# Queries, keys and values laid out on the host per group of 64 queries, in a chunked attention with two MLPs

## The diff under test

The host builds three arrays with one block per group: the queries transposed, with the two heads of a pair on separate halves of the partitions and zeros between them; the memory keys and the window of 88 keys, transposed; and the values of the same window, with the memory values first. The kernel loads each block straight into the buffer that the matmuls read, three groups deep. Stage T is gone from the lists of all engines, with its PSUM copies on ScalarE, and the remaining 12 or 18 stages of a run are dealt over the same 32 chunks. All loads of a group are now issued together two groups ahead; before, the values came one group ahead.

```diff
@@ stage_order
-    order = [("T", 0), ("S", 0), ("T", 1), ("S", 1)]
+    order = [("S", 0), ("S", 1)]
     for i in range(groups - 2):
-        order += [("A", i), ("V", i), ("T", i + 2), ("S", i + 2)]
+        order += [("A", i), ("V", i), ("S", i + 2)]
     return order + [("A", groups - 2), ("V", groups - 2), ("A", groups - 1), ("V", groups - 1)]
...
-ALONE_TENSOR = steps("T0 S0 T1 S1 T2 T3 A0 S2 V0 A1 S3 V1 A2 V2 A3 V3")
-ALONE_SCALAR = steps("T0 T1 E0 T2 E1 A0 T3 E2 V0 A1 A2 E3 V1 V2 A3 V3")
+ALONE_TENSOR = steps("S0 S1 A0 S2 V0 A1 S3 V1 A2 V2 A3 V3")
+ALONE_SCALAR = steps("E0 E1 A0 E2 V0 A1 E3 V1 A2 V2 A3 V3")
@@ attention_mlp_mlp
-        q_raw = sb("q_raw", [P, RAW_RING, H * D])
-        k_raw = sb("k_raw", [P, K_RING, H * D])
-        k_prefix = sb("k_prefix", [PREFIX, H * D])
-        v_raw = sb("v_raw", [KEYS, RAW_RING, H * D])
-        q_T = sb("q_T", [P, PAIRS, P])
-        k_T = sb("k_T", [P, PAIRS, KEYS])
+        q_T = sb("q_T", [P, ATT_RING, PAIRS * P])
+        k_T = sb("k_T", [P, ATT_RING, PAIRS * KEYS])
+        v_win = sb("v_win", [KEYS, ATT_RING, H * D])
@@ block.sync (load_q, load_k, load_prefix and load_v are gone)
+            def load_group(b, i12, ahead):
+                G, slot = b * GPS + i12, i12 % ATT_RING
...
+                if ahead:
+                    sp.wait_ge(scored, G + 1 - ATT_RING)
+                sp.dma_start(q_T[:, slot, :], q_src).then_inc(qk_loaded[slot], 16)
+                sp.dma_start(k_T[:, slot, :], k_src).then_inc(qk_loaded[slot], 16)
+                if ahead:
+                    sp.wait_ge(mixed, G + 1 - ATT_RING)
+                sp.dma_start(v_win[:, slot, :], v_src).then_inc(v_loaded[slot], 16)
 
             def load_ahead(b, first, groups, last=False):
                 for i in range(first, first + groups):
...
+                    if i + 2 < GPS:
+                        load_group(b, i + 2, True)
+                    elif not last:
+                        load_group(b + 1, i + 2 - GPS, True)
...
+            load_group(0, 0, False)
+            load_group(0, 1, False)
             load_piece(0, 0)
+            load_group(0, 2, False)
             load_piece(0, 1)
             load_piece(0, 2)
             for c in range(3, NC):
                 load_piece(0, c)
...
+                if c in (3, 6, 8):
+                    load_group(0, (3, 6, 8).index(c) + 3, True)
                 if c in (14, 18, 22, 26):
                     load_ahead(0, FIRST_GPB + (c - 14) // 4, 1)
@@ block.tensor, stage
-                if what == "T":
-                    if i12 == 0:
-                        for p in range(PAIRS):
-                            nc.tensor.transpose(ps_a[:, p * PREFIX:(p + 1) * PREFIX], k_prefix[:, p * P:(p + 1) * P],
-                                                ident[0:PREFIX, 0:PREFIX])
...
-                        last = nc.tensor.transpose(turned_ps[:, p * QT:(p + 1) * QT],
-                                                   k_raw[rows, i12 // 2 % K_RING, p * P:(p + 1) * P], ident[rows, rows])
...
-                        last = nc.tensor.transpose(turned_ps[:, (PAIRS + p) * QT:(PAIRS + p + 1) * QT],
-                                                   q_raw[rows, i12 // 2 % RAW_RING, p * P:(p + 1) * P],
-                                                   ident[rows, rows])
...
-                elif what == "S":
-                    pe.wait_ge(k_T_ready, G + 1)
-                    pe.wait_ge(q_T_ready, 2 * G + 2)
+                if what == "S":
+                    pe.wait_ge(qk_loaded[slot], loads_of(batch, i12, 32))
@@ block.scalar, turned (only the copy of probs_T is left)
-                        nc.scalar.copy(k_T[:, :, NMEM:PREFIX], k_T[:, :, KEYS - KEPT:KEYS]).then_inc(k_T_begun, 1)
...
-                    nc.scalar.copy(k_T[:, :, PREFIX:KEYS], ps[:, 0]).then_inc(k_T_ready, 1)
-                    for hh in range(2):
-                        rows = slice(hh * D, (hh + 1) * D)
-                        nc.scalar.copy(q_T[rows, :, hh * QT:(hh + 1) * QT], ps[rows, 1]).then_inc(q_T_ready, 1)
@@ kernel (host)
+    laid["q_t"] = q_t.reshape(b * groups, 2 * d, h * QT)
+    laid["k_t"] = windows(inputs["k"], inputs["mem_k"]).transpose(0, 2, 4, 1, 3).reshape(b * groups, 2 * d, -1)
+    laid["v_w"] = windows(inputs["v"], inputs["mem_v"]).transpose(0, 3, 1, 2, 4).reshape(b * groups, keys, h * d)
```

More of the change, by code:

```diff
@@ L24 @@
 H_BANKS = 2
-RAW_RING = 3
-K_RING = 2
+ATT_RING = 3
 def stage_order(groups):
-    order = [("T", 0), ("S", 0), ("T", 1), ("S", 1)]
+    order = [("S", 0), ("S", 1)]
     for i in range(groups - 2):
-        order += [("A", i), ("V", i), ("T", i + 2), ("S", i + 2)]
+        order += [("A", i), ("V", i), ("S", i + 2)]
     return order + [("A", groups - 2), ("V", groups - 2), ("A", groups - 1), ("V", groups - 1)]
@@ L61, in chunk_order, with attention_mlp_mlp @@
     return order + [("second", ft - 2), ("second", ft - 1)]
-def attention_mlp_mlp(nc, q, k, v, mem_k, mem_v, w1a, w2a, w1b, w2b, x2_dram, out):
-    B, H, S, D = q.shape
-    NMEM = mem_k.shape[2]
+def attention_mlp_mlp(nc, dims, q_t, k_t, v_w, w1a, w2a, w1b, w2b, x2_dram, out):
+    B, H, S, D, NMEM = dims
     DM, DF = w1a.shape
@@ L83, in attention_mlp_mlp @@
     assert PIECE == DM
-    KEPT = LEFT + RIGHT
-    PREFIX = NMEM + KEPT
     FIRST_BUSY = spread(stage_order(FIRST_GPB), NC)
@@ L143, in attention_mlp_mlp @@
         ps_b = psum("ps_b", [P, 512])
-        q_T_zeroed = sem("q_T_zeroed")
-        prefix_zeroed = sem("prefix_zeroed")
-        v_zeroed = sem("v_zeroed")
         half_set = sem("half_set")
@@ L151, in attention_mlp_mlp @@
         mask_built = sem("mask_built")
[L152 to L156, removed]
+        qk_loaded = [sem(f"qk_loaded{i}") for i in range(ATT_RING)]
+        v_loaded = [sem(f"v_loaded{i}") for i in range(ATT_RING)]
         piece_loaded = [sem(f"piece_loaded{i}") for i in range(PIECES_STAGED)]
@@ L159, in attention_mlp_mlp @@
         w_ready = sem("w_ready")
[L160 to L164, removed]
         scored = sem("scored")
@@ L195, in attention_mlp_mlp @@
         CREDIT_H, CREDIT_A, CREDIT_G, CREDIT_Y, CREDIT_STORE = H_BANKS, A_RING, G_RING, 2, 1
[L197 to L201, removed]
         w_src = [(w1a.rearrange("(k p) f -> p k f", p=P), w2a.rearrange("(t p) n -> p t n", p=P)),
@@ L205, in attention_mlp_mlp @@
         out_view = out.rearrange("(t p) n -> p t n", p=P)
-        x2_raw = q_raw[:].rearrange("p s n -> p (s n)").rearrange("p (k t) -> p k t", k=KT)
-        assert RAW_RING * H * D == KT * TOK
+        x2_raw = q_T[:].rearrange("p s n -> p (s n)").rearrange("p (k t) -> p k t", k=KT)
+        assert ATT_RING * PAIRS * P == KT * TOK and GPS % ATT_RING == 0
         y_tiles = y_out[:].rearrange("p (k t) -> p k t", k=KT)
@@ L227, in own_block, with loads_of @@
             return rows, src.rearrange("p (a b) -> p a b", a=PAIRS)[:, :, hh * QT:(hh + 1) * QT]
[L229 to L236, removed]
+        def loads_of(batch, i12, each):
+            return each * (batch * (GPS // ATT_RING) + i12 // ATT_RING + 1)
         block = ctx.enter_context(nc.Block())
@@ L241, in _ @@
         def _(sp):
[L242 to L281, removed]
+            def load_group(b, i12, ahead):
+                G, slot = b * GPS + i12, i12 % ATT_RING
+                row = G if isinstance(G, int) else bass.ds(G, 1)
+                q_src, k_src, v_src = (t[row] if isinstance(G, int) else
+                                       t[row].rearrange("o p n -> p (o n)") for t in (q_t, k_t, v_w))
+                if ahead:
[5 more added lines that the diff above has]
+                sp.dma_start(v_win[:, slot, :], v_src).then_inc(v_loaded[slot], 16)
@@ L283, in load_ahead @@
             def load_ahead(b, first, groups, last=False):
                 for i in range(first, first + groups):
[L287 to L294, removed]
@@ L295, in load_ahead @@
-                    if i + 1 < GPS or not last:
-                        load_v(*ahead[1])
+                    if i + 2 < GPS:
+                        load_group(b, i + 2, True)
+                    elif not last:
+                        load_group(b + 1, i + 2 - GPS, True)
             def load_piece(m, c):
@@ L324, in load_x2 @@
                 else:
-                    sp.wait_ge(queries_turned, B * GPS)
+                    sp.wait_ge(scored, B * GPS)
                 sp.dma_start(x2_raw, x2_view[:, :, bass.ds(n * TOK, TOK)]).then_inc(x2_loaded, 16)
@@ L340, in _ @@
             sp.sem_inc(y_stored, CREDIT_STORE)
[L342 to L348, removed]
+            load_group(0, 0, False)
+            load_group(0, 1, False)
             load_piece(0, 0)
[L350 to L353, removed]
+            load_group(0, 2, False)
             load_piece(0, 1)
-            load_v(0, 1, 1)
             load_piece(0, 2)
-            load_v(0, 2, 2)
             for c in range(3, NC):
                 load_piece(0, c)
[L361 to L368, removed]
+                if c in (3, 6, 8):
```

(115 more changed lines are left out.)

## The program it belongs to

```python
# attention: 4 batches, 8 heads, 768 positions, head size 64, 8 memory keys
for c in range(S // 32):                       # chunks of 32 queries
    k_ctx = k[:, :, max(0, 32*c - 16):min(S, 32*c + 32 + 8)]     # v_ctx likewise
    k_full = concatenate([mem_k, k_ctx]); v_full = concatenate([mem_v, v_ctx])
    scores = (q_c @ k_full.T) / sqrt(64); scores -= max(scores)
    a = exp(scores); a = a / (sum(a) + 1e-9)
    out[:, :, c] = a @ v_full
x = heads side by side                         # 3072 tokens x 512
h = x @ w_in;  x = (h * clip(h + 3, 0, 6) / 6) @ w_out           # 512 -> 2048 -> 512
h = x @ w2_in; x = max(0.01 * h, h) @ w2_out
```

## Where the time went without the edit

| what | value |
|---|---|
| time, median of 3 runs | 1258.43 us (1257.01 to 1258.88) |
| span of the profiled execution | 1256.8 us |
| TensorE matmuls busy | 1238.1 us, 99% |
| VectorE, ScalarE, GpSimd busy | 42%, 37%, 9% |
| DMA | 57.99 MB, 118636 packets, 86308 of them under 512 B |
| transposes of keys (L447), of queries (L451) beside the chunks | 176 and 176, in 44 groups; 237 and 224 ns each |
| VectorE for one group's C / N / x_lo, between 300 and 560 us | 0.55+0.55+0.56 / 0.55+0.17+0.18+0.56 / 2x0.42 us |
| ScalarE for one group's two x_hi, same stretch | 2x0.37 us |
| granted TensorE clock at 0:20, 20:30, 30:40, 40:60, 60:100 us | 1.00, 0.76, 0.50, 0.86, 1.00 |

### Profiler output for the unedited kernel

One profiled execution on the slowest core, in us unless ns is written; L12 is line 12 of the kernel. 1 busy time (PEld: TensorE's weight loads), 2 busy tenths in 40 slices (PEclk: granted clock), 3 DMA queues, 4 the chain that ended last, 5 costly groups with the idle time before them and its releaser, 6 DMA issues.

```text
span 1256.8 us, 19594 instructions
## 1 busy us (share of the span) xinstructions
PE 1238.1 (99%) x7504; PEld 1170.4 (93%) x7504; DVE 523.2 (42%) x1051; ACT 462.9 (37%) x1020; POOL 113.6 (9%) x112
## 2 busy tenths in 40 slices
PE   6999999999999999999999999999999999999998
PEld 5899999999999999999999998989999999999997
DVE  5565455543544544445544242323333232323222
ACT  3564455444434444434443222322222222222222
POOL 5360000000000000000009910000000000000000
PEclk8799999999999999999999999999999999999999
DMA  7353040311202103103014410101010101010000
GB/s 172 83 151 69 6 93 13 68 30 40 59 20 72 30 11 75 31 7 76 12 56 129 151 34 1 51 1 50 0 50 0 50 0 50 0 50 1 26 1 26
DMA packets 118636, 57.99 MB, mean 46 GB/s; under 512 B 86308, under 2 KB 111396, under 8 KB 118564
## 3 DMA queue, kind: packets, MB, share of 16 engines
q1 hardware_dynamic: 118564, 56.96, 17.5%
HBM read 44.37 MB, written 12.58 MB: 45 GB/s over the span
## 4 chain that ended last, share of the span: by engine, by line
PE 97%; ACT 1%; DVE 1%; issue 0%; DMA 0%; SPq 0%; ACTq 0%
PE ps_h L495 43%; PE ps_y L513 21%; PE ps_y L519 21%; PE ps_a L464 3%; PE ps_a L483 3%; PE ps_b L472 2%; PE ps_b L447 1%; PE ps_b L451 1%; PE ps_y L483 0%; DMA k_prefix<-in_k 0%; DVE probs L726 0%; PE ps_h L447 0%; ACT q_T L591 0%; ACT probs_T L594 0%; DVE g_lo L751 0%
## 5 line engine op out<-in xcount | busy, mean ns | idle before, releaser
L495 PE MATMUL ps_h<-x_hi,w_hi 128*128 128x384 f32 (+1 forms) x1088 | 365.2, 336 | 2.7 <-DVE x_lo L735 1.8
L495 PE MATMUL ps_h<-x_hi,w_lo 128*128 128x384 f32 (+1 forms) x1088 | 356.8, 328 | 0.0
L495 PE MATMUL ps_h<-x_lo,w_hi 128*128 128x384 f32 (+1 forms) x1088 | 356.0, 327 | 0.0
L751 DVE TENSOR_TENSOR g_lo<-act_f,g_hi 128x384 fp32r<-128x384 f32 (+1 forms) x272 | 161.1, 592 | 132.9 <-ACT g_hi L621 128.7
L495 PEld LDWEIGHTS ps_h<-x_hi,w_hi 128*128 128x128 f32 x1088 | 206.4, 190 | 9.9 <-DVE x_lo L735 2.1
L495 PEld LDWEIGHTS ps_h<-x_lo,w_hi 128*128 128x128 f32 x1088 | 206.5, 190 | 4.8
L495 PEld LDWEIGHTS ps_h<-x_hi,w_lo 128*128 128x128 f32 x1088 | 206.1, 189 | 0.0
L513 PE MATMUL ps_y<-g_hi,w_hi 128*128 128x384 f32 (+1 forms) x576 | 190.0, 330 | 0.4 <-DVE g_lo L751 0.4
L746 DVE TENSOR_TENSOR act_f<-act_f,ps_h 128x384 f32<-128x384 f32 x128 | 70.9, 554 | 282.6 <-ACT act_f L615 282.6
L513 PE MATMUL ps_y<-g_hi,w_lo 128*128 128x384 f32 (+1 forms) x576 | 183.0, 318 | 0.0
L513 PE MATMUL ps_y<-g_lo,w_hi 128*128 128x384 f32 (+1 forms) x576 | 182.9, 318 | 0.0
(11 more groups left out here) (65 smaller groups left out, 1025.2 us busy)
## 6 DMA issues: line engine op xcount, KB each, us to landing
w_raw<-in_moe_w_in SPq DMA_DIRECT2D x32, 256.0 KB, 2.9
w_raw<-in_moe_w_out SPq DMA_DIRECT2D x32, 256.0 KB, 2.6
v_raw<-in_v SPq DMA_DIRECT2D x40, 176.0 KB
q_raw<-x SPq DMA_DIRECT2D x8, 768.0 KB, 5.6
q_raw<-in_q SPq DMA_DIRECT2D x23, 256.0 KB, 3.8
out<-y_out SPq DMA_DIRECT2D x7, 768.0 KB, 4.0
k_raw<-in_k SPq DMA_DIRECT2D x19, 256.0 KB, 3.9
x<-y_out SPq DMA_DIRECT2D x12, 384.0 KB, 3.4
```

Source lines behind the costliest of these rows:

```text
L495: last = nc.tensor.matmul(ps_h[:, t % H_BANKS, 0:cols.stop - cols.start], w, x[:, par, kt, cols], start=(n == 0), stop=(n == 3 * KT - 1))
L751: nc.vector.tensor_tensor(g_lo[:, t % G_RING, 0:width], act_f[:, t % A_RING, 0:width], g_hi[:, t % G_RING, 0:width].bitcast(F32), ALU.subt ...
```

## Measured

New time over old: 0.9705, so faster.

The kernel after takes 1221.08 us (median of 4 runs, 1218.99 to 1222.89) against 1257.84 us before (median of 4): a ratio of 0.9705, 95% interval 0.9694 to 0.9717, or 36.8 us less. The forecast was 1231 us, 1222 to 1241.

A forecast was written before the change was run, and what follows sets the result against it. TensorE's order was taken as the bound, with 97% of the chain that ended last being matmul time. 1258.4 - 32 (T removed) - 3 (start) + 8 (stalls and load waits) = 1231 us, between 1222 and 1241.

The forecast's parts named there:

- the term of 32 us: TensorE's queue: about 0.74 us per T removed, 31 us for 44 groups, plus about 1 us for prefix transposes of three batches.
- a little less counted for gaps that stay: Beside the chunks: reduction for remaining gaps when pricing 44 removed T at about 0.74 us each, giving 31 us.
- The start: Before the first chunk: first scores begin near 5.5 instead of 8.50 us; first chunk, at 35.98, about 3 us sooner.
- The stalls from the closer packing: First MLP: 0.8 us at A0 in five 384-token runs; 2 us plus 1.5 us in the six-group 256-token run.
- This wait: First run: weight loads queue behind value loads that wait for a mix, costing 0 to 3 us.
- The strongest way to a slower kernel: Every S waits for the split of x or its load, over 0.85 us in 44 groups: about 1263 us; slower: 0.03.

## Looking back

### Why the prediction was right in its reasons and wrong in its size

**The direction and the main cause were right: the change is worth what the transposes of keys and queries took in TensorE's order.** The forecast was a gain of 27 us, to 1231 us; the gain is 36.8 us, to 1221.1 us. With those transposes alone put back, at their old places, host layout and new loads kept, the kernel took 1256.8 us against 1218.1 us without them, and was as slow as the kernel before (ratio 0.9991). Over the seven runs of tokens behind the first, where the start and the clock play no part, it is 553.6 us in the kernel before, 552.4 us with the transposes back and 517.5 us without them. With the old loads kept and the turning alone left out it took 1214.0 us. TensorE has no idle time where the attention lies between the chunks of the MLP (with nothing turned and the stages at their old places it was busy for 80.24 us of an 80.24 us run), so its time comes off the end in full; ScalarE's copies, gone as well, lay beside it.

**The step that failed is the price of one turn, the term of 32 us.** The forecast read 0.74 us from the last matmul before the transposes to the first behind them, and then counted only 31 us for 44 groups, "with a little less counted for gaps that stay", where 44 x 0.74 is 32.6; it added 1 us for the transposes of the memory keys. Measured is 0.84 us: the second matmul behind an interruption also comes late, 0.28 us after the first instead of 0.17 us, and no gap stayed. That makes 36.9 us for the 44 groups, and 37.9 us with three times 0.34 us for the memory keys, where 32 was forecast. These 5.9 us, 4.4 of them from the price and the rest from the deduction, are the larger part of the miss of 10 us, and they alone move the forecast to 1225 us.

**The start was read nearly right.** 3 us were forecast, since VectorE carries the four groups that run alone. The first scores came 4.4 us earlier, at 4.12 us where about 5.5 was expected, and the first chunk 2.4 us earlier; in a second profile of the kernel after it is 3.3 us.

**TensorE's clock was not in the sum.** After the first chunk began, the kernel before worked at 1.2 GHz for 9.6 us (35.98 to 45.6), the kernel after for 4.7 us (33.56 to 38.3). At half the rate that is 2.4 us less lost. The first run of 256 tokens saved 4.90 us as a whole, 1.5 us more than its four turns at 0.84 us; the other 0.9 us went elsewhere in that run and are not traced. The table of the kernel before had the low stretch, with 0.50 and 0.86, and the forecast took it as it was. Its place isn't the change's doing in any way that the runs show: it ended at 35.1, 37.2, 37.6, 38.9 and 41.6 us in other variants and in the second profile, with and without turning. The kernel before has one profile alone, so whether it always stays low so long is open; as far as the runs show, these 1.5 us belong to the executions and not to the change. The Trainium skill, page "TensorE: Matmul & The Clock Gate", section "What's actually happening", says that the warm-up varies from run to run of the same kernel; two profiles of the kernel after agree, with the high level from 38.3 and from 38.9 us and the low one for 4.7 and 6.2 us of the chunks.

**The stalls from the closer packing were right.** The forecast had 0.8 us at the first A (turning of the probabilities) of each of five 384-token runs, and in the 256-token run with six groups 2 us there and 1.5 us at the S (scores) behind V. Measured are 0.85 us five times; and in the 256-token run 1.28 us at A and 4 x 0.65 us at S, of which about 0.9 us had been there before. Together 7.3 us against 7.5. With the stages at their old places, and still nothing turned, these stalls were gone. That kernel took 1218.1 us and not some 1214, mainly because weight loads then queued behind a value load that waited for its buffer: TensorE waited 1.9 us for one weight piece, and the clock fell once behind it. This wait had been put at 0 to 3 us for the kernel after, with about 0.5 us of it in the sum; there it cost nothing.

**The sum.** 37.9 + 2.4 + 1.5 - 7.3 = 34.5 us of the 35.7 between the two profiled spans; 0.4 us of the rest lies where the loop of the instruction stream begins anew, and the remainder is not assigned. The medians differ by another 1.1 us; the profiled execution of the kernel after was its slowest.

**The strongest way to a slower kernel** was that each of the 44 S stages would wait for over 0.85 us, for about 1263 us. By the forecast's own terms, 1258.4 - 32 - 3 + 37.4, that is 1261 us. Only four of the 44 waited behind the split of x, 0.4 us each by the profile, 0.65 us by the starts of the matmuls.

**What the host layout does to the loads is worth nothing in the chunks.** Packets under 512 B fell from 86308 to 3904, and a 384-token run with its turning left out takes 80.24 us with either kind of load. The Trainium skill, page "DMA: Bandwidth & Descriptors", section "Specifications", gives 512 B as the smallest transfer for line rate. No run here measured the rate of the queue alone; with a DMA share of 0.17 to 0.18 in that run there was room for either.

### What to carry to other kernels

Where one engine is busy throughout, price a stage in its order from the steady spacing before it to the steady spacing behind it, so that the late second matmul is in it, and not to the first instruction behind it: here half of the price, 0.41 of 0.84 us, was that of interrupting at all, so leaving a break out gives about twice what making it shorter does. When stages are taken out of an evenly dealt list, the others move closer, and their distances in chunks must be weighed again against the side engines' chains: the stalls cost 7.3 us here, against a gain of 36.8 us. With the stages at their old distances the stalls were gone, but a weight load came late, and the kernel was only 2.9 us faster (1218.1 us). And a load that waits for a late buffer holds every load behind it in the same queue, so whether it hurts depends on where the stage that frees the buffer stands.

### What was not expected of the hardware

- One 64x64 transpose between 384-column matmuls costs 0.41 us, seven more only 0.06 us each, although the profile gives each a length of 0.22 to 0.27 us. The lengths overlap and don't add up to a price.
- Between 384-column matmuls, the second one behind any other stage (turning, scores, turning of the probabilities, mixing) starts 0.26 to 0.28 us after the first, instead of 0.17 us.
- The granted clock may fall shortly behind a wait and not do so behind another: after a wait of 1.9 us it was 0.50 for 3.4 us in the kernel without turning and with the stages at their old places, while the same kernel with all the transposes or with one of them put back waited 2.2 or 2.4 us at the same kind of place and shows no fall.
- The profile's PEclk counts time without a clock record as full speed: it says 1.00 from 30 to 40 us of the kernel after, where the 256-column matmuls follow at 0.21 us up to 38.3 us, the pace of the low level.
